# Head-by-head scores, weight sums moved to VectorE and a new order of loads in a windowed attention followed by two expert layers

### What is the reference?

```python
k_sum = k.reshape(B, H, nb, 32, D).max(axis=3)
v_sum = v.reshape(B, H, nb, 32, D).mean(axis=3)
scores_l = scale * q @ k.T ; masked to |i - j| < 16
scores_s = scale * q @ k_sum.T + log(32)
a = softmax(concat([scores_l, scores_s]))
attn = a @ concat([v, v_sum])
x = attn.transpose(0, 2, 1, 3).reshape(1536, 512)
g = x @ w_gate                       # 512 x 1536
x = (g * sigmoid(g) * (x @ w_val)) @ w_out
h = x @ w_in                         # 512 x 2048
h = where(h >= 1, h, where(h <= -1, 0, (h + 1)**2 / 4))
out = h @ w_out2
```

### What was edited?

- Scores: a matmul takes one head (64 contraction rows, 64 output columns), and the eight of a tile go to the four 64x64 quarters of the array in turn, into two PSUM banks. The zeros beside the queries and their clearing go. The value matmuls are reordered alike.
- Loads: queries come in one transfer per pair of tiles, keys and values too. The values of the first 12 tiles get room of their own (`v_s`), so their loads wait for no matmul; keys of batch 1 and its tokens for the value sums are loaded after all queries, keys and values of batch 0. The sums of values of batch 1 are multiplied after the last scores of batch 0.
- Sums of weights, the low part of `wout` and all sums of activations move from GpSimd to VectorE.
- The late tiles' exponentials are done like the first ones', four activations with bias and running sum, in place of a GpSimd shift, one activation and a VectorE sum.
- In phases 2 and 3, the activation (`rel_of`, `hid_of`) of six of the 16 chunks is done during the units and the other ten spread over the output part; in phase 2 the activation splits for phase 3 start four blocks later.
- The second y bank goes: `p2` of a unit waits for `c11` of the unit before. Transposes of the first tiles use one bank.

```diff
-X0, X1, Y0, Y1, V0, V1, AT0, AT1 = 6, 1, 7, 3, 4, 5, 0, 2
+X0, X1, Y0, V0, V1, AT0, AT1, AT2 = 6, 1, 7, 4, 5, 2, 0, 3
+HID_EARLY = [2 * r for r in range(CH2 // 2 - 2)]
+HID_LATE = [i for i in range(CH2) if i not in HID_EARLY]
...
+        def pair_at(i, half):
+            r, x = divmod(i, 2)
+            return 2 * x + (half if r == 0 else 1 - half)
...
# SyncE, load_qk and load_v
-                for hh in range(2):
-                    rows = slice(hh * D, (hh + 1) * D)
-                    ...
-                    sp.dma_start(q[rows, c0:c0 + 2, :, hh * QT:(hh + 1) * QT], src).then_inc(loaded, 16)
-                for i in range(2):
-                    ...
+                sp.dma_start(q[:, c0:c0 + 2].rearrange("p s a i -> p (s a i)"),
+                             q_t[b, :, t0 * PAIRS * QT:(t0 + 2) * PAIRS * QT]).then_inc(loaded, 16)
...
-                if pr >= 4:
-                    sp.wait_ge(attn_done, 2 * pr - 6 if pr < 6 else 2 * pr - 2)
+                if pr == FIRST:
+                    sp.wait_ge(trans_done, LAST_A)
+                elif pr >= FIRST + 2:
+                    sp.wait_ge(attn_done, 2 * pr - 2)
...
             load_qk(0)
+            load_qk(1)
             load_v_tok(0)
-            load_qk(1)
+            load_qk(2)
             load_v(0)
-            load_qk(2)
-            load_v_sum(0)
             load_v(1)
-            load_v_sum(1)
             load_qk(3)
+            load_first_sums(0)
+            load_v(2)
+            load_w(0)
+            load_qk(4)
+            load_v(3)
+            load_first_sums(1)
+            load_qk(5)
+            load_v(4)
+            load_v(5)
+            load_w(1)
             load_k_raw(1, 0)
             load_k_raw(1, 1)
-            load_v(2)
-            load_v_sum(2)
-            load_v(3)
-            load_v_sum(3)
             load_v_tok(1)
-            load_qk(4)
-            load_qk(5)
-            load_w(0)
-            load_v(4)
-            load_w(1)
-            load_v(5)
+            sp.wait_ge(scores_done, 8)
             load_w(2)
...
# TensorE, scores
-                for a in range(PAIRS):
-                    last = nc.tensor.matmul(dst[:, a], q[:, r, a], k[:, r, :, a], start=True, stop=True)
+                for x in range(2):
+                    for half, row in ((0, 0), (1, 1), (1, 0), (0, 1)):
+                        a = pair_at(2 * row + x, half)
+                        rows = slice(row * D, row * D + D)
+                        last = nc.tensor.matmul(dst[half * QT:half * QT + QT, row, x * COLS:x * COLS + COLS], q[rows, r, a], k[rows, r, :, a],
+                                                start=True, stop=True)
...
# VectorE, in every unit
+                    if u < u1:
+                        weight_sums(u + 1)
+                        if u:
+                            w_lo_a(u + 1)
+                    else:
+                        wout_part_lo(k, 0)
...
+                    if k >= 2 and r >= 2:
+                        hid_of(k, HID_EARLY[r - 2])
...
# VectorE, in the output part
                 for i in range(1, CH_LEN[k]):
-                    if k >= 2 and i < CH_LEN[k] - 1:
-                        hid_of(k, i + 1)
-                    if i > 1:
-                        hid_part_lo(k, i)
+                    wout_part_lo(k, i)
+                    hid_part_lo(k, i)
+                    if k >= 2 and i < len(HID_LATE):
+                        hid_of(k, HID_LATE[i])
...
# GpSimd
-            def shift(s):
-            def weight_sums(u):
-            def x_sums(k, m):
-            def wout_part_lo(k, i):
```

More of the change, by code:

```diff
@@ L135, in build @@
         prob = at("prob", 203776, [2, PAIRS, COLS])
[L136 to L145, removed]
+        mask = at("mask", 207872, [2 * MASKS, COLS])
+        ident = at("ident", 210944, [P])
+        k_sum = at("k_sum", 211456, [B, 2, PAIRS, SUB])
+        neg_max = at("neg_max", 212480, [RING, PAIRS])
+        total = at("total", 212544, [RING, PAIRS])
+        denom = at("denom", 212608, [RING, PAIRS])
+        inv = at("inv", 212672, [RING, PAIRS])
+        half = at("half", 212736, [1])
+        ps = ctx.enter_context(nc.psum_tensor("ps", [P, 8, 512], F32))
+        bank = [ps[:, i] for i in range(8)]
         def quads(i):
@@ L151, in tile_out, with score_banks @@
             return bank[i][:, 0:PAIRS * QT].rearrange("p (a c) -> p a c", a=PAIRS)
-        score_ps = (quads(0), quads(1))
-        trans_ps = (quads(2), quads(3))
+        def score_banks(s):
+            b = 0 if s < LAST_A and s % 2 == 0 else AT0
+            return ps[:, b:b + 2, 0:2 * COLS]
+        def pair_at(i, half):
+            r, x = divmod(i, 2)
+            return 2 * x + (half if r == 0 else 1 - half)
+        trans_ps = quads(X0)
         attn_ps = (tile_out(4), tile_out(5))
-        v_sum_ps = (bank[6], bank[7])
+        v_sum_ps = (bank[Y0], bank[Y0])
         def x_ps(u):
@@ L161, in y_ps @@
         def y_ps(u):
-            return bank[(Y0, Y1)[u % 2]][:, 0:T]
+            return bank[Y0][:, 0:T]
         def v_ps(u):
@@ L169, in buf_of, with qk_slots, v_slots @@
             return pr if pr < 4 else pr % 2
-        def slots_of(pr):
+        def qk_slots(pr):
             j = buf_of(pr)
-            return (q_a, k_a, v_a) if j < 2 else (q_b, k_b, v_b), 2 * (j % 2)
+            return (q_a, k_a) if j < 2 else (q_b, k_b), 2 * (j % 2)
+        def v_slots(pr):
+            return (v_s, 2 * pr) if pr < FIRST else (v_a, 2 * (pr % 2))
         def qk_count(pr):
-            return 16 * sum(5 if e in (6, 7) else 4 for e in range(pr + 1) if buf_of(e) == buf_of(pr))
+            return 16 * sum(3 if e in (6, 7) else 2 for e in range(pr + 1) if buf_of(e) == buf_of(pr))
         def v_count(pr):
-            return 16 * sum(3 if e < 4 or e in (6, 7) else 2 for e in range(pr + 1) if buf_of(e) == buf_of(pr))
+            return 16 if pr < FIRST else 16 * (2 + (pr - FIRST) // 2)
         def prob_of(s):
@@ L197, in build @@
         k_sum_placed = sem("k_sum_placed")
-        q_cleared = sem("q_cleared")
         sel_ready = sem("sel_ready")
         qk_loaded = [sem(f"qk_loaded{j}") for j in range(4)]
-        v_loaded = [sem(f"v_loaded{j}") for j in range(4)]
+        v_first_loaded = [sem(f"v_first_loaded{j}") for j in range(FIRST)]
+        v_first_sums = [sem(f"v_first_sums{j}") for j in range(2)]
+        v_late_loaded = [sem(f"v_late_loaded{j}") for j in range(2)]
         scores_done = sem("scores_done")
@@ L304, in load_qk @@
                     sp.wait_ge(scores_done, 2 * pr - 6 if pr < 6 else 2 * pr - 2)
-                for hh in range(2):
-                    rows = slice(hh * D, (hh + 1) * D)
-                    src = q_t[b, rows, t0 * PAIRS * QT:(t0 + 2) * PAIRS * QT].rearrange(
-                        "p (s a i) -> p s a i", s=2, a=PAIRS)
-                    sp.dma_start(q[rows, c0:c0 + 2, :, hh * QT:(hh + 1) * QT], src).then_inc(loaded, 16)
-                for i in range(2):
-                    c = (t0 + i) * (QT // SUB) * PAIRS * SUB
-                    sp.dma_start(k[:, c0 + i, 0:WSUBS].rearrange("p c a j -> p (c a j)"),
-                                 k_t[b, :, c:c + WSUBS * PAIRS * SUB]).then_inc(loaded, 16)
+                sp.dma_start(q[:, c0:c0 + 2].rearrange("p s a i -> p (s a i)"),
+                             q_t[b, :, t0 * PAIRS * QT:(t0 + 2) * PAIRS * QT]).then_inc(loaded, 16)
+                keys = k_t[b, :, t0 * QT * PAIRS:t0 * QT * PAIRS + WIN * PAIRS]
+                both = bass.AP(keys.tensor, keys.offset, [keys.ap[0], (QT * PAIRS, 2), (1, WIN * PAIRS)])
+                sp.dma_start(k[:, c0:c0 + 2, 0:WSUBS].rearrange("p s c a j -> p s (c a j)"), both).then_inc(loaded, 16)
                 if pr in (6, 7):
@@ L321, in load_v, with load_first_sums, load_late_sums @@
                 b, t0 = divmod(2 * pr, TILES)
-                (_, _, v), c0 = slots_of(pr)
-                if pr >= 4:
-                    sp.wait_ge(attn_done, 2 * pr - 6 if pr < 6 else 2 * pr - 2)
[L325 to L334, removed]
+                v, c0 = v_slots(pr)
+                if pr == FIRST:
+                    sp.wait_ge(trans_done, LAST_A)
+                elif pr >= FIRST + 2:
+                    sp.wait_ge(attn_done, 2 * pr - 2)
+                rows = v_rows[b, t0 * QT:t0 * QT + WIN, :]
+                both = bass.AP(rows.tensor, rows.offset, [rows.ap[0], (QT * DM, 2), (1, DM)])
+                loaded = v_first_loaded[pr] if pr < FIRST else v_late_loaded[pr % 2]
+                sp.dma_start(v[0:WIN, c0:c0 + 2], both).then_inc(loaded, 16)
+            def load_first_sums(j):
+                sp.wait_ge(v_sum_ready, 1)
+                c0, c1 = ((0, 4), (4, TILES))[j]
+                sp.dma_start(v_s[WIN:, c0:c1], v_sum[WIN:, 0].unsqueeze(1).to_broadcast([P - WIN, c1 - c0, DM])
+                             ).then_inc(v_first_sums[j], 16)
+            def load_late_sums(j):
+                sp.wait_ge(v_sum_ready, 2)
```

(155 more changed lines are left out.)

281 lines of the change are left out of this document (96 added, 185 removed).

### What does the profiler show before the change?

How to read it: one execution, slowest core, us unless ns; L and a number is a source line. 1 busy time by engine, 2 the same in 40 slices (tenths; PEclk the granted TensorE clock), 3 DMA queues, 4 the chain that set the end, 5 groups by cost and what they waited for, 6 DMA issues and landing times.

```text
span 681.8 us, 9619 instructions
## 1 busy us (share of the span) xinstructions
PE 607.8 (89%) x3528; PEld 556.8 (82%) x3528; DVE 435.0 (64%) x565; ACT 347.0 (51%) x624; POOL 326.3 (48%) x305
## 2 busy tenths in 40 slices
PE   3729589999999999999999999995988999979997
PEld 2527488899888999999999999994766899967775
DVE  7416887677668555656576645569797455575664
ACT  2525466566763436555544445553663355644443
POOL 1214377676678372766574644525372334322231
PEclk9869899999999999999999999998999999998999
DMA  9697414344041211213212201410111223011112
GB/s 288 194 237 198 138 34 125 98 120 116 9 153 48 62 47 35 90 63 110 93 46 62 62 32 62 140 63 31 47 46 48 94 93 109 9 41 45 62 47 92
DMA packets 43374, 59.47 MB, mean 87 GB/s; under 512 B 16064, under 2 KB 19648, under 8 KB 43072
## 3 DMA queue, kind: packets, MB, share of 16 engines
q1 hardware_dynamic: 43328, 58.87, 28.2%
HBM read 54.66 MB, written 3.15 MB: 85 GB/s over the span
## 4 chain that ended last, share of the span: by engine, by line
PE 55%; POOL 16%; DVE 12%; issue 8%; ACT 4%; SPq 3%; DMA 1%; ACTq 0%; POOLq 0%
PE bank L470 31%; PE bank L613 11%; PE bank L583 8%; DVE h L1071 3%; DVE rel L1068 3%; POOL h L1254 2%; POOL masked L1213 2%; DVE hid_lo L1061 2%; POOL wout_lo L1259 2%; POOL w_sum L1224 2%; PE bank L431 2%; PE bank L442 2%; POOL prob L1207 2%; POOL w_sum L1229 2%; ACT rel L846 1%
## 5 line engine op out<-in xcount | busy, mean ns | idle before, releaser
L470 PE MATMUL bank<-x_hi,w_hi 128*128 128x384 f32 x560 | 191.4, 342 | 14.8 <-ACT part L802 6.8
L470 PE MATMUL bank<-x_lo,w_hi 128*128 128x384 f32 x560 | 187.7, 335 | 0.0
L470 PE MATMUL bank<-x_hi,w_lo 128*128 128x384 f32 x560 | 187.6, 335 | 0.0
L1259 POOL TENSOR_TENSOR wout_lo<-wout_raw,wout_hi 128x512 fp32r<-128x512 f32 x56 | 85.0, 1519 | 152.3 <-ACT wout_hi L825 152.3
L470 PEld LDWEIGHTS bank<-x_hi,w_hi 128*128 128x128 f32 x560 | 105.5, 188 | 18.1 <-issue 9.0
L470 PEld LDWEIGHTS bank<-x_hi,w_lo 128*128 128x128 f32 x560 | 105.7, 189 | 0.1
L470 PEld LDWEIGHTS bank<-x_lo,w_hi 128*128 128x128 f32 x560 | 105.4, 188 | 0.0
L613 PE MATMUL bank<-wout_hi,hid_lo 128*128 128x512 f32 x192 | 78.7, 410 | 22.5 <-DVE hid_lo L1061 22.5
L825 ACT ACTIVATE wout_hi<-wout_raw 128x512 fp32r<-128x512 f32 x56 | 35.3, 630 | 110.0 <-PE bank L613 59.6
L1061 DVE TENSOR_TENSOR hid_lo<-h,hid_hi 128x768 fp32r<-128x768 f32 x56 | 70.0, 1250 | 29.0 <-ACT hid_hi L838 29.0
L1224 POOL TENSOR_TENSOR w_sum<-w_raw 128x256 f32<-128x256 f32 x40 | 40.1, 1002 | 87.5 <-DVE w_lo L1024 87.5
(11 more groups left out here) (103 smaller groups left out, 1035.5 us busy)
## 6 DMA issues: line engine op xcount, KB each, us to landing
w_raw<-w_dram SPq DMA_DIRECT2D x80, 256.0 KB, 2.9
wout_raw<-w_dram SPq DMA_DIRECT2D x56, 256.0 KB, 2.6
k_a<-k_t_dram SPq DMA_DIRECT2D x20, 192.0 KB, 4.0
v_a<-v_rows_dram SPq DMA_DIRECT2D x20, 192.0 KB, 4.0
v_tok<-v_rows_dram SPq DMA_DIRECT2D x4, 768.0 KB, 9.9
out_dram<-y_out SPq DMA_DIRECT2D x12, 256.0 KB, 2.1
q_a<-q_t_dram SPq DMA_DIRECT2D x20, 128.0 KB, 4.7
k_raw<-k_t_dram SPq DMA_DIRECT2D x2, 1056.0 KB, 7.0
```

The lines of the kernel that those rows point to most:

```text
L470: last = nc.tensor.matmul(dst, lhs, rhs, start=start and kk == 0 and i == 0, stop=kk == 1 and i == 2, skip_group_check=not start)
L1259: nc.gpsimd.tensor_tensor(wout_lo[:, n % 2], wout_raw[:, n % RAWS], wout_hi[:, n % 2], ALU.subtract).then_inc(wout_lo_ready, 1)
```

### How long did it take before?

| | |
|---|---|
| median of 3 runs | 685.88 us (683.97 to 687.24) |
| the profiled execution | 683.62 us, span 681.8 us, granted clock 0.972 |
| TensorE matmuls busy (share) | 607.8 us (89%) |
| VectorE, ScalarE, GpSimd busy | 435.0, 347.0, 326.3 us |
| stretch 0 to 60 us (first 12 attention tiles) | TensorE 31.6 us busy, DMA engines 0.89 busy, 244 GB/s, granted clock 0.83 |
| stretch 75 to 160 us (phase 0 with late tiles) | TensorE 74.4, VectorE 67.1, ScalarE 52.0, GpSimd 60.3 of 85 us |
| stretch 600 to 682 us (end of phase 3) | TensorE 70.6, VectorE 46.4 of 82 us |

### Did it help?

The kernel now needs 2.9% less time.

| | before | after |
|---|---|---|
| median | 685.83 us | 665.51 us (665.31 to 666.18) |
| ratio to before, 95% interval | 1 | 0.9707 (0.9683 to 0.9731) |
| profiled execution, its span | 683.62, 681.8 us | 665.31, 663.4 us |

The account below looks back on a forecast made before the run. TensorE, busy 89% of the span, was taken as the bound, leaving its idle stretches and own work to win. Gains of 12, 9, 17 and 4 us, 42 in all, less some 6, gave about 36: 649 us, range 634 to 669.

Parts of the forecast that it names:

- two terms at the start: Forecast gains before the output part of phase 0: 12 us up to the late units, 9 us in them.
- three later ones: Forecast 17 us won in phases 2 and 3, 4 us in earlier output parts, some 6 us given back.
- First stage: Start of the kernel: room for all batch 0 values mostly ends both load-queue stalls; 12 us won.
- Late units of phase 0: Phase 0 units: GpSimd leaves the chain and scores may halve; 0.8 us a unit, 9 us won.
- GpSimd leaves the chain: Phase 0 units, recurring every 10.2 us through GpSimd: VectorE takes the weight sums; part of 9 us.
- feared serial quarters: Scores of 24 tiles: quarter matmuls don't overlap, 0.9 us more each, 21 us; slower result given 0.05.
- Phases 2 and 3: Last two phases: six of 16 activation chunks move into units, the rest behind the split; 17 us won.
- Output parts of phases 0 and 1: Output parts of the first two phases lose small GpSimd waits; 4 us won.
- Give-back by fuller VectorE units in phases 1 to 3: Units of phases 1 to 3: tighter VectorE, with the single y bank, gives back some 6 us.
- slower end: Whole kernel: quarters don't overlap and VectorE paces 28 later units; about 690 us, slower given 0.05.
- the later units: 28 later units: VectorE, with weight sums and early activations, paces each by over 1 us; slower given 0.05.

### Why was the prediction right about the direction and too high on the gain?

The kernel took 665.5 us, inside the range of 634 to 669 and 16.5 us above the 649 forecast. The main cause of the gain is the last two phases, which got 22.2 us shorter; 17.2 of these are time in which TensorE no longer stands idle. The main cause of the shortfall is the order of work in the late units of phase 0 (the 12 units into which the attention tiles of batch 1 are laid), where 11.1 us were lost: with that order alone put back, the kernel took 649.4 us. That the range held is in part luck. The two terms at the start came out 28.7 us worse than counted, and three later ones together 11.1 us better; without these the time would have been above 669.

1. **First stage, counted 12 us, measured 3.4.** The step was: room for the values of the first tiles ends both standstills of the load queue, 14.6 us for value matmuls and 8.2 for the value sums. The first went. The second does not hang on room: the transfer of the sums waits for ScalarE's copy, and the queue now stood 13.6 us for it with everything else behind. The first product started 5.8 us sooner. From there to the first late value matmul 2.4 us were given back: TensorE waited 6.6 us for the first late tile, whose softmax now comes after the activation sums, and 2.2 us for an activation's low part, for which it had waited 6.1 us before. All its waits in that stretch grew only from 7.9 to 8.8 us; the granted clock was 0.77 there and 0.83 before, and no run separates the rest. With the one transfer issued later, the first product started a further 7.3 us sooner and the kernel took 658.1 us. So most of the term was obtainable. That the transfer engines were 0.89 busy over the first 60 us was taken for a limit, when they stood half idle from 20 to 30 us, before the change and after it.

2. **Late units of phase 0, counted as 9 us won, measured 11.1 us lost.** This is the step that failed: "GpSimd leaves the chain", with busy time as the argument that nothing takes its place. What took its place is a chain through VectorE and ScalarE. In every second unit the exponentials, the split of the weight sums and a 1.28 us table load stood ahead of the silu that frees the bank of the next unit's first product. That made 14.5 us of waits in five units, and after three of the five the next matmuls ran slower: TensorE was busy 106.4 us with what took it 101.2 at full clock. Neither engine was near full (from 75 to 160 us, ScalarE 54.4 and VectorE 56.8 of 85 us, less than before on VectorE), so busy shares could not show it; the order of the instructions in the diff could. With the silu ahead and the softmax at the unit's end again, the stretch took 108.2 us, not 122.9; with the weight sums and the low part of wout back on GpSimd and the new order, 113.2; with both, 104.4. The form of the exponentials is no cause: in its old form, with the old order, the kernel was 3.8 us slower. Even with the order repaired, the move of the sums off GpSimd won nothing here: TensorE stood idle 7.0 us in the 108.2, as in the kernel before (7.1 of 111.8), and 3.5 us with the sums on GpSimd. What was won is TensorE's own time, 104.7 to 101.2 us busy. The quarter matmuls explain most of it: a tile's scores took 0.60 us for 0.89, about 3 us for the ten tiles of the stretch. So the quarters overlap, though the time fell to two thirds and not to half. The feared serial quarters did not occur. The Trainium skill, "TensorEngine Tiling (Array Packing)", Key Properties, says that different tiles can execute in parallel; the trace agrees, with 16 instructions in 0.60 us.

3. **Phases 2 and 3, counted 17 us, measured 22.2.** The step was: with the activation out of its way, the split of the hidden block is ready in time. It held: TensorE's idle time there fell by 17.2 us, from 23.2 to 6.0. The other 5.0 us, not counted, are busy time, 257.3 to 252.3 us for the same products. But the schedule of chunks is only one half of the cause. With the old schedule alone put back, 11.0 us of the 22.2 went; with the sums of weights and the low part of wout alone back on GpSimd, 8.3 us. The second half fits VectorE running undisturbed, since in that run it had less work and its split of the hidden block was late all the same (10.7 us of waits instead of 5.1). The split in the kernel before, in the kernel after, and with those operations back on GpSimd (busy us, mean ns of one, then idle time before it):

```profile
L1061 DVE TENSOR_TENSOR hid_lo<-h,hid_hi 128x768 fp32r<-128x768 f32 x56 | 70.0, 1250 | 29.0 <-ACT hid_hi L838 29.0
```

```profile
L1097 DVE TENSOR_TENSOR hid_lo<-h,hid_hi 128x768 fp32r<-128x768 f32 x56 | 54.2, 968 | 1.4
```

```profile
L1077 DVE TENSOR_TENSOR hid_lo<-h,hid_hi 128x768 fp32r<-128x768 f32 x56 | 75.3, 1345 | 52.7 <-ACT hid_hi L860 52.3
```

The Trainium skill, "SBUF — State Buffer", section "SBUF: two separate sides", says that a VectorE operation with two SBUF inputs and a GpSimd operation that reads SBUF hold one shared port pair in turns, each for a whole instruction. The traces agree: undisturbed the split took 0.94 to 0.96 us, and each longer one (25 of 56 before, 1 after, 37 with the operations back) ended 0.81 to 0.83 us after the end of a GpSimd operation that ran when it started.

4. **Output parts of phases 0 and 1, counted 4 us, measured 4.8.** Right, and in the main for the reason given: TensorE's waits there for the low part of wout, 3.9 us before, were gone. That operation took 1519 ns on GpSimd and 702 on VectorE. With it and the sums of weights back on GpSimd only 1.9 of the 4.8 us returned, and 1.5 us of waits; the activation sums stayed on VectorE in that run.

5. **Give-back by fuller VectorE units in phases 1 to 3, counted 6 us, measured 0.9** (units of phase 1, 85.2 to 86.1 us; those of phases 2 and 3 keep the 56.2 us each). The 0.9 us are not VectorE's either: with the silu's old place they took 85.3 us with the weight sums still on VectorE, and with the sums back on GpSimd and the new place 86.0. VectorE at 47 of 56 us in the units of phase 2 delays nobody, and TensorE shows no wait for the single y bank. The price of the fuller VectorE was paid in phase 0, where the move of the sums cost 9.7 us with the new order and 3.8 with the old.

The five measured terms make the 18.4 us between the two spans. The slower end that the prediction names, 690 us, does not come out of its own terms: 650 us with 21 for serial quarters and 28 for the later units is 699, or 693 without the 6 already given back.

### What carries over to other kernels?

When work moves between engines that run fixed programs, read the new program order first and the busy shares second: list for each engine what now stands ahead of the instruction that frees a bank or a buffer for TensorE, and add up that column; some 4 us of harmless-looking work ahead of a silu, in every second of 12 units, cost 16 us of 665 here. A transfer that must wait for a result belongs behind all loads that need not wait. And a move that helps one phase may cost another, so compare the traces stage by stage: the sums on VectorE brought 8.3 us in the last two phases and took 9.7 in the first, which the total alone hid.

### What did the runs show of the hardware that was not expected?

- VectorE did four weight sums of 128x256 in 1.9 us a unit (432, 620, 416 and 425 ns) where GpSimd took 3.6 us (1002, 807, 848 and 929 ns). Moving 260 us of busy time off GpSimd raised VectorE's by only 38.6 us: the weight sums and the low part of wout take 115 us there instead of 228, and VectorE's own two-input operations got faster as well, the split of the hidden block from 70.0 to 54.2 us.
- A standstill of 3.9 us was followed by some 6 us at 1.2 GHz. The four other waits for the silu were alike, 2.65 to 2.66 us each, and did not cost the same: the 12 product matmuls after them took 2.32, 2.96, 2.34 and 2.97 us, after the first wait 4.18.
- The switch of ScalarE's table cost 1.28 us on the chain, with the silu starting 0.01 us behind it. The Trainium skill, "ScalarE: Activation LUTs", section "What ACT_TABLE_LOAD costs", adds about 1.38 us of drain to each switch; the chain shows none here, where the instruction ahead had ended 0.02 us before the load, and the measurement decides.
